# Turned order of scores and transposes, joined score moves, spread routing and constant products at the start of a fused attention, MoE, MoE kernel

**Trace summary.** One profiled execution on the slowest core, in us unless ns is written; L12 is line 12 of the kernel. 1 busy time (PEld: TensorE's weight loads), 2 busy tenths in 40 slices (PEclk: granted clock), 3 DMA queues, 4 the chain that ended last, 5 costly groups with the idle time before them and its releaser, 6 DMA issues.

```text
span 1279.8 us, 23007 instructions
## 1 busy us (share of the span) xinstructions
PE 1247.5 (97%) x8056; PEld 1167.1 (91%) x8056; DVE 713.7 (56%) x1759; ACT 550.2 (43%) x1220; POOL 644.3 (50%) x529
## 2 busy tenths in 40 slices
PE   7999999968999999999999999999999999999998
PEld 6999999968999999988989989988998998998996
DVE  8999999972222222687654534534544543543552
ACT  6787777765665543323223322312412421422320
POOL 6655557519888764545335334344443532533512
PEclk9999999998999999999999999999999999999999
DMA  4364433237665652011101101001011010110101
GB/s 123 114 191 143 143 100 127 85 98 253 167 172 190 185 171 67 34 34 66 34 33 67 33 33 66 33 33 66 33 53 45 33 66 33 33 66 33 33 0 68
DMA packets 72452, 107.26 MB, mean 84 GB/s; under 512 B 7206, under 2 KB 38758, under 8 KB 72384
## 3 DMA queue, kind: packets, MB, share of 16 engines
q1 hardware_dynamic: 67792, 97.29, 23.3%
q10 hardware_dynamic: 2816, 4.72, 2.1%
q0 software_dynamic: 1776, 4.37, 0.9%
HBM read 94.92 MB, written 11.81 MB: 83 GB/s over the span
## 4 chain that ended last, share of the span: by engine, by line
PE 93%; DVE 3%; ACT 2%; issue 1%; DMA 1%; POOLq 0%; DVEq 0%; ACTq 0%
PE psum L1664 30%; PE psum L1711 26%; PE psum L1594 8%; PE psum L1577 7%; PE psum L1428 6%; PE psum L1438 6%; PE psum L1453 5%; PE psum L1653 2%; PE psum L1471 1%; ACT wsplit L696 1%; PE psum L1566 1%; DVE raw L980 1%; DVE acts L989 1%; ACT acts L696 0%; DVE small L980 0%
## 5 line engine op out<-in xcount | busy, mean ns | idle before, releaser
L1664 PE MATMUL psum<-wsplit,acts 128*128 128x512 f32 x1728 | 396.6, 390 | 0.0
L1664 PEld LDWEIGHTS psum<-wsplit,acts 128*128 128x128 f32 x1728 | 323.0, 188 | 66.1
L1711 PE MATMUL psum<-acts,wsplit 128*128 128x288 f32 x1800 | 260.9, 295 | 0.0
L1711 PEld LDWEIGHTS psum<-acts,wsplit 128*128 128x128 f32 x1800 | 247.2, 188 | 1.1
L653 POOL TENSOR_TENSOR wsplit<-raw,wsplit 128x512 fp32r<-128x512 f32 x64 | 85.9, 1365 | 297.8 <-ACT wsplit L696 297.8
L1392 DVE SCALAR_TENSOR_TENSOR x<-psum,eqr,x 128x512 f32<-128x512 f32 x126 | 94.6, 751 | 234.2 <-PE psum L1664 234.2
L643 POOL TENSOR_TENSOR wsplit<-raw,wsplit 128x512 fp32r<-128x512 f32 x109 | 140.1, 1323 | 139.6 <-ACT wsplit L696 139.6
L934 ACT ACTIVATE acts<-psum 128x288 fp32r<-128x288 f32 x240 | 92.2, 410 | 193.3 <-DVE psum L1358 118.3
L696 ACT ACTIVATE acts<-psum 128x384 fp32r<-128x384 f32 (+2 forms) x304 | 120.1, 448 | 115.8 <-PE psum L1594 56.0
L696 ACT ACTIVATE wsplit<-raw 128x512 fp32r<-128x512 f32 x301 | 169.6, 623 | 0.1
L941 ACT ACTIVATE raw<-psum 128x288 f32<-128x288 f32 x60 | 24.4, 407 | 299.8 <-PE psum L1711 299.8
(11 more groups left out here) (168 smaller groups left out, 1476.0 us busy)
## 6 DMA issues: line engine op xcount, KB each, us to landing
raw<-in_moe_w_dram SPq DMA_DIRECT2D x32, 1024.0 KB, 5.4
raw<-in_moe_w_dram SPq DMA_DIRECT2D x64, 512.0 KB, 4.2
raw<-in_k_dram SPq DMA_DIRECT2D x15, 576.0 KB, 3.7
raw<-in_q_dram SPq DMA_DIRECT2D x15, 576.0 KB, 3.9
raw<-in_v_dram SPq DMA_DIRECT2D x16, 288.0 KB, 4.5
slots_in<-zero SPq DMA_DIRECT2D x3, 1536.0 KB, 8.7
x<-slots_in ACTq DMA_DIRECT2D x7, 576.0 KB, 7.0
out_dram<-zero SPq DMA_DIRECT2D x3, 768.0 KB, 6.5
```

Of the source, the lines that this page charges most:

```text
L1664: last = mm(psum[:, bank, :], hs[a][:, l, tile * P:(tile + 1) * P], w2f[z][:, l, :], start=(l == 0 and (a, z) == (0, 0)), stop=(l == LF - ...
L1711: last = mm(psum[:, bank, 0:QN], w1f[a][:, x, cc, i * P:(i + 1) * P], src(z, cc), start=(not adds and cc == 0 and (a, z) == (0, 0)), stop= ...
```

**Timings so far.**

- median of 3 runs: 1281.7 us (1281.13 to 1282.16)
- the profiled execution's own time: 1281.55 us, span 1279.8 us
- TensorE, busy over the span: 1247.5 us (97%)
- VectorE: 713.7 us (56%)
- ScalarE: 550.2 us (43%)
- GpSimd: 644.3 us (50%)

**Computes.**

```python
# q, k, v: (2, 8, 1152, 64); w_gate (512, 8), w1 (8, 512, 1024), w2 (8, 1024, 512)
q_pool = q.reshape(B, H, S // 2, 2, D).mean(axis=3)            # 576 queries a head
scores = scale * np.matmul(q_pool, k.transpose(0, 1, 3, 2))
attn = np.exp(scores - np.max(scores, axis=-1, keepdims=True))
attn = attn / (np.sum(attn, axis=-1, keepdims=True) + 1e-09)
x = np.matmul(attn, v)  # then (B * S // 2, H * D) = (1152, 512)

logits = x @ w_gate; expert_idx = np.argmax(logits, axis=1)    # first MoE, capacity 288
# each expert takes its first 288 rows in order: disp, pos, keep
h = np.maximum(np.einsum('ecd,edf->ecf', disp, w1), 0.0)
y = np.einsum('ecf,efd->ecd', h, w2)
out[i] = gate_w[i] * y[expert_idx[i], pos[i]]                  # where keep[i], else 0

P = np.exp(logits - logits.max())                              # second MoE, on out
for _ in range(8):                                             # rows, columns, scale
    P /= P.sum(1, keepdims=True) + 1e-09; P /= P.sum(0, keepdims=True) + 1e-09; P *= N / E
out = sum(P[:, e:e + 1] * (np.maximum(x @ w1[e], 0.0) @ w2[e]) for e in range(E))
```

**Patch.** The scores of tile t+2 go ahead of the transposes of tile t on TensorE; the exponential of tile t+1 goes ahead of the high parts of tile t on ScalarE; both moves of tile t+2 go ahead of the low parts of tile t on VectorE. Three moves a tile become two, one of two chunks that lie in neighbouring PSUM banks and one of one chunk; the score banks become 0 to 3, the transposes' 4 to 6, the value products' 7. The transposes of the 64-query tile use 64 columns of the identity and not 128. Routing steps of the first batch move from head 9 to head 10, and one from head 10 to 11. TensorE runs 14 products of constants into the value bank as soon as the memsets of three constants are through, and then waits for the rest as before. The low parts of the first head's queries from column 256 on are made by GpSimd and not by VectorE.

```diff
--- before.py
+++ after.py
@@ -190,8 +190,10 @@
         rs, rsr, cs, csr, gm = keep[:, 0:NT], drop[:, 0:NT], held, base[:, 0:E], pos[:, 0:4]
         g11 = den[0:1, 0:1]
         psum = ctx.enter_context(nc.psum_tensor("psum", [P, 8, 512], F32))
-        BPT, TBANKS, BPV = 3, 3, 6
-        RING = (0, 1, 2, 7)
+        BPT, TBANKS, BPV = 4, 3, 7
+        RING = (0, 1, 2, 3)
+        MOVES = ((0, 2), (2, 1))
+        MOVES_LAST = ((0, 1), (1, 2))
         BTURN = RING[1]
         POS0 = QT * FD
         assert POS0 + QT * E <= 512
@@ -215,6 +217,7 @@
         k0_done = sem("k0_done")
         q0_hi = sem("q0_hi")
         q0_done = sem("q0_done")
+        q0_late = sem("q0_late")
         ks_done = sem("ks_done")
         misc_ready = sem("misc_ready")
         lgh_done = sem("lgh_done")
@@ -604,6 +607,14 @@
                     in_=token[0:w, n:n + 1], in_offset=None,
                     bounds_check=N - 1, oob_is_err=False).then_inc(owned, 16)
 
+            pool.wait_ge(consts, 21)
+            for a in (0, 1):
+                pool.wait_ge(q0_hi, 2 + a + 1)
+                if a:
+                    pool.wait_ge(q0_late, 1)
+                pool.tensor_tensor(qs[0][1][a * DH:(a + 1) * DH, QA:Q], q0raw[:, 0, QA:Q],
+                                   qs[0][0][0:DH, QA:Q].bitcast(F32), ALU.subtract).then_inc(q0_late, 1)
+            pool.wait_ge(q0_late, 2)
             for g in range(1, G):
                 split_head(g)
                 if SCALE0 <= g < SCALE0 + 3:
@@ -732,14 +743,14 @@
                         evac_ot(g - 1, 0)
                     if t == 2 and not first:
                         evac_ot(g - 1, 1)
+                    if not (last and t == QT - 1):
+                        exps(*ahead(g, v, t, 1))
                     for c in range(NC):
                         p_hi(g, v, t, c)
                         if c == 0 and t == QT - 1:
                             if first:
                                 act.wait_ge(consts, 21)
                             row_sums(g)
-                    if not (last and t == QT - 1):
-                        exps(*ahead(g, v, t, 1))
                     if g == CHOOSE0 and t == 3:
                         exp_gate(0)
                     if g == 2 and t == 0:
@@ -970,16 +981,20 @@
                 ins.then_inc(s, 1)
                 dve.wait_ge(s, count)
 
-            def move_scores(g, v, t, c):
+            def move_scores(g, v, t, i):
                 b = buf(v, t)
+                c, n = (MOVES if t < QT - 1 else MOVES_LAST)[i]
+                bank = s_bank(t, c)
+                assert s_bank(t, c + n - 1) == bank + n - 1
                 if c == 0 and not (is_first(g) and t < NP):
                     dve.wait_ge(pt_ready, SCH * g + NC * (t - NP + 1))
                 if c:
                     dve.wait_ge(s_moved, SCH * g + NC * t + c)
-                dve.wait_ge(s_ready, SCH * g + NC * t + c + 1)
-                nc.vector.tensor_scalar(prob[b][:, c * CH:(c + 1) * CH], psum[:, s_bank(t, c), 0:CH],
-                                        QSCALE, low[:, b, c - 1:c] if c else None, ALU.mult, ALU.min,
-                                        accum_out=low[:, b, c:c + 1]).then_inc(s_moved, 1)
+                dve.wait_ge(s_ready, SCH * g + NC * t + c + n)
+                nc.vector.tensor_scalar(prob[b][:, c * CH:(c + n) * CH].rearrange("p (a k) -> p a k", a=n),
+                                        psum[:, bank:bank + n, 0:CH],
+                                        QSCALE, low[:, b, 0:1] if c else None, ALU.mult, ALU.min,
+                                        accum_out=low[:, b, NC - 1:NC] if c else low[:, b, 0:1]).then_inc(s_moved, n)
 
             def p_lo(g, v, t, c):
                 r, col = gcol(t)
@@ -1016,29 +1031,29 @@
             def head(g, v):
                 first, last = is_first(g), is_last(g)
                 for t in range(QT):
+                    for i in (0, 1):
+                        if not (last and t >= QT - 2):
+                            move_scores(*ahead(g, v, t, 2), i)
+                    if g == CHOOSE0 and t == 1:
+                        mark_expert(0)
+                        gate_input(0)
+                    if g == PLACE0 and t == 0:
+                        one_hot(0)
+                    if g == PLACE0 and t == 1:
+                        slot_limit(0)
                     for c in range(NC):
                         p_lo(g, v, t, c)
-                        if not (last and t >= QT - 2):
-                            move_scores(*ahead(g, v, t, 2), c)
                         if t == 0 and c == 1 and not first:
                             row_sums(g - 1)
                     if t == TURN and not first:
                         scale_logits(g - 1)
                         scale_output(g - 1)
-                    if g == CHOOSE0:
-                        if t == 0:
-                            add_heads(lg[:, tiles(0), :], 0, NH)
-                            best_expert(0)
-                        elif t == 1:
-                            mark_expert(0)
-                            gate_input(0)
-                        elif t == 2:
-                            one_hot(0)
-                        elif t == 4:
-                            slot_limit(0)
+                    if g == CHOOSE0 and t == 0:
+                        add_heads(lg[:, tiles(0), :], 0, NH)
+                        best_expert(0)
                     if g == PLACE0 and t == TURN:
                         slot_number(0)
-                    if g == PLACE0 and t == QT - 1:
+                    if g == PLACE0 + 1 and t == 0:
                         scatter_index(0)
                     if g == PLACE0 and t == 1:
                         gate_weight(0)
@@ -1137,9 +1152,9 @@
                 nc.vector.tensor_tensor(ksp[0][DH:P, cs_], k0raw[:, cs_], ksp[0][0:DH, cs_].bitcast(F32),
                                         ALU.subtract).then_inc(k0_done, 1)
 
-            def q0_lo(i, cols):
+            def q0_lo(cols):
                 for a in (0, 1):
-                    dve.wait_ge(q0_hi, 2 * i + a + 1)
+                    dve.wait_ge(q0_hi, a + 1)
                     nc.vector.tensor_tensor(qs[0][1][a * DH:(a + 1) * DH, cols], q0raw[:, 0, cols],
                                             qs[0][0][0:DH, cols].bitcast(F32), ALU.subtract).then_inc(q0_done, 1)
 
@@ -1148,14 +1163,13 @@
                 nc.vector.tensor_tensor(q0raw[:, 0, cols], q0raw[:, 0, cols], q0raw[:, 1, cols],
                                         ALU.add).then_inc(q0_summed, 1)
             k0_lo(0)
-            q0_lo(0, slice(0, QA))
+            q0_lo(slice(0, QA))
             for c in range(1, NC):
                 k0_lo(c)
-            for c in range(NC):
-                move_scores(0, 0, 0, c)
-            q0_lo(1, slice(QA, Q))
-            for c in range(NC):
-                move_scores(0, 0, 1, c)
+            for i in (0, 1):
+                move_scores(0, 0, 0, i)
+            for i in (0, 1):
+                move_scores(0, 0, 1, i)
             dve.wait_ge(consts, 21)
             nc.vector.tensor_scalar(ebase16[:, :, :], ebase[:, :].unsqueeze(1).broadcast_to([P, QT, E]), 1.0 / P, None, ALU.mult).then_inc(lim_ready, 1)
             over_heads(head)
@@ -1410,7 +1424,10 @@
                 u = v % 2
                 if g == 0:
                     if t in (0, 2) and c == 0:
-                        pe.wait_ge(q0_done, 2 if t == 0 else 4)
+                        if t < 2:
+                            pe.wait_ge(q0_done, 2)
+                        else:
+                            pe.wait_ge(q0_late, 2)
                     if t == 0:
                         pe.wait_ge(k0_done, c + 1)
                 elif t == 0 and c == 0:
@@ -1434,9 +1451,11 @@
                 pe.wait_ge(exp_done, QT * g + t + 1)
                 if not (is_first(g) and m < TBANKS):
                     pe.wait_ge(pl_done, SCH * g + NC * t + c - TBANKS + 1)
+                w = qw(t)
                 for j in range(JC):
-                    last = nc.tensor.transpose(psum[:, BPT + m % TBANKS, j * P:(j + 1) * P],
-                                               prob[buf(v, t)][:, (c * JC + j) * P:(c * JC + j + 1) * P], ident[:, :])
+                    last = nc.tensor.transpose(psum[:, BPT + m % TBANKS, j * P:j * P + w],
+                                               prob[buf(v, t)][0:w, (c * JC + j) * P:(c * JC + j + 1) * P],
+                                               ident[0:w, 0:w])
                 last.then_inc(pt_ready, 1)
 
             VSTEPS = 2 * KJ
@@ -1511,13 +1530,16 @@
                 for t in range(QT):
                     nxt = not (last and t >= QT - 2)
                     for c in range(NC):
-                        turn_probs(g, v, t, c)
-                    for c in range(NC):
                         if nxt:
                             scores(*ahead(g, v, t, 2), c)
+                    for c in range(NC):
+                        turn_probs(g, v, t, c)
```

(3 more changed lines are left out.)

**Outcome.** Change in run time: -0.54%.

The changed kernel took 1274.5 us (median of 6 runs, 1274.28 to 1275.27), beside 1281.62 us for the kernel before in the same comparison: a ratio of 0.9946, 95% interval 0.9933 to 0.9958, or 7.1 us less. The profiled execution took 1274.39 us, its span was 1272.7 us.

What follows compares the result with a forecast made beforehand. In the attention TensorE was taken to set the pace, with VectorE close behind. The terms 2 + 2 + 1 + 1 = 6 us were taken as 5.2, giving 1276.5 us, range 1272.0 to 1281.0 us.

Steps and rivals of the forecast that it cites:

- 2 us for the steady heads: Steady attention heads: turned order closes only short gaps, counted as 2 us; one group's transpose weight loads waited 3.1 us.
- The narrow transposes save 0.01 us each: 64-query tile in the attention: 144 narrower transposes may save 0.01 us each, about 1 us.
- The start gives 2 us: Start of the attention: raised clock, freed VectorE and earlier exponential bring 2 us in sum, bounded by TensorE's idle 2.0 us.
- by the constant products 0.5: First score products: constant products raise TensorE's clock, worth up to 2 us, perhaps 0.5 counting because VectorE must finish splits.
- the freed VectorE and the exponential: First two tiles: VectorE loses 0.99 us of work; the earlier exponential lets the second tile's transposes, at 15.04 us, start earlier.
- counted with up to 0.99 us: First two tiles: VectorE loses 0.99 us of low query parts between their moves, GpSimd being idle then.
- Routing 1 us: Heads 9 and 10: routing costs TensorE 1.4 us of idle; spreading it and freed VectorE time should bring 1 us.
- The slower case: Every tile: low parts behind two long moves release transpose banks late, 0.05 us for 80 tiles, 1285.7 us; chance 0.06 slower.
- The 0.8 us taken off for VectorE's limit: Whole sum: the 6 us of gains was taken as 5.2 because VectorE remains near its limit.

**Why the prediction was right.**

The forecast was 1276.5 us with 1272.0 to 1281.0 and a chance of 0.77 for faster; the measured time is 1274.5 us. The main cause is the turned order together with the joined moves: with both undone and all else kept the kernel took 1279.93 us, 5.4 of the 7.1 us. Measured by the start of the ten weight loads that turn a head's output, once a head, these 5.4 us are 1.3 before the first such mark, 2.6 in the eleven distances of the steady heads and 1.5 in the three around the routing. In every steady head the order removes a wait of 0.19 us that TensorE had for ScalarE's exponential; in the heads with the routing the joined moves make VectorE's list of work shorter (with three moves in the turned order those distances take 51.65 us, with two 49.38).

- **TensorE sets the pace, so the order can only close short gaps; 2 us for the steady heads.** Right in kind and size. The output turns of neighbouring heads, 16.27 us apart before, were 16.06 apart with the order and joined moves but wide transposes: 0.21 us a head, 2.1 us over the eleven steady distances. The size was partly luck: the prediction took it from 3.1 us of waits of one of two groups of transposes; the other, whose tile lies in another buffer, had 2.2 us more, and some of both lay in the routing heads.
- **The narrow transposes save 0.01 us each, about 1 us.** The total was right, at most 1.3 us (with wide ones 1275.77), by the wrong reasoning. From their first load to the next product's load nine narrow ones take 0.71 us and not 1.04, 0.04 us each; but TensorE stands still for 0.25 us ahead of them, which leaves 0.07 us a head. With the middle chunk of each head's last tile wide, 16 of 48 chunks, the kernel took 1280.18 us, 5.7 more: each change of the number of rows costs, and the form pays only when it is entered once.
- **The start gives 2 us, by the constant products 0.5, by the freed VectorE and the exponential the rest.** The first output turn came 1.33 us earlier. No part brought this alone. Without the constant products it came 1.15 us later (and the kernel took 1276.31 us, 1.8 more); with them, but with the order of before and three moves, it came at 39.24 us, where the kernel before had 39.29. So the order was needed as well. Taking the low query parts from VectorE, counted with up to 0.99 us, was worth 0.5 us or nothing (1275.01 without, with runs that reach 1274.4): GpSimd's split of the second head ended at 20.73 us and the second head's scores could not start before. GpSimd was idle where the prediction called it so, but it did not follow what GpSimd's next task holds back.
- **Routing 1 us.** The three distances around the routing fell by 1.97 us, twice that. The joined moves alone are worth 2.3 us there. With the routing steps left in place the kernel took 1277.05 us and those distances 52.24 us, longer than the 51.35 of the kernel before; but two of its VectorE operations took 2.0 us longer than elsewhere, TensorE waited 1.6 us for what stood behind them and then ran 3.4 us at a granted clock of 0.50. Whether the spreading is always needed, or was in an execution of this kind, is open.
- **The slower case, late transpose banks behind two long moves,** did not come in the steady heads (15.99 us with two moves, 15.98 with three). A loop of that kind came where the joined moves stood in the old order, at 1324.8 us.

The stretches thus sum to 6.3 us, 3.0 in the steady heads, 1.3 at the start and 2.0 in the routing, where the prediction's terms were 3, 2 and 1: the total of 6 came out well because one term was too large and another too small. The 0.8 us taken off for VectorE's limit was not needed.

The parts don't add up one by one, since they need each other. ScalarE's new order alone on the kernel before gave 1394.32 us, and the joined moves in the old order 1324.8 us; in each a loop of two engines waiting for each other closed. Of the time after the last mark, 0.8 us of the 7.1, no run tells the cause; that stretch varies by as much between kernels whose code is the same there.

**What to carry to other kernels.**

When three engines pass tiles around, turn the order on all of them in one step, and write down for each operation what stands ahead of it on its own queue: the loop that opens when only one is turned cost 9% here, while the full turn gained. Where an engine shows 100% busy, measure a repeated mark, here one output turn a head, since 0.2 us a head was invisible in the busy share. When a step is moved back and the kernel slows down by more than its work, look in that profile for single operations that took longer than before and for a lower granted clock, before the whole difference is put down to the step. A narrower operation is worth its saving less the cost of entering and leaving its shape, so do all of them in one stretch.

**What the hardware showed that was not expected.**

Going from weight loads of 128 rows to loads of 64 rows cost TensorE a gap here: 0.25 us ahead of nine transposes that save 0.33 us by themselves, and about 0.3 us for one further pair of changes. The Trainium skill says in TensorEngine Tiling (Array Packing), Key Properties: "Changing tiling mode (not just tile) drains the TensorE". The gap of 0.25 us would fit, if loads of 64 rows among loads of 128 are such a change; that the gap is this drain, and not something else that goes with the number of rows, no run here shows.

The first 12 score products of the kernel before took about 350 ns each and later ones 167 (6 in 1.00 us of loads), about the ratio of the two levels of 1.2 and 2.4 GHz, while the profile's granted clock says 1.00 for the first 11 us of either kernel. The trace tells why: its first clock record, at the full level, is at 12.3 us in the kernel before, at 6.4 us in the kernel after and at 15.1 us in the kernel without the constant products, and ahead of it the column shows 1.00 without a record. In the kernel after, the record falls within the 5.8 us of constant products, and the loads of the first two score products took 0.30 us. So at the start the pace of the products told what the clock column didn't.

Two small VectorE operations of the routing on 128x40 elements took 1.37 and 1.05 us in the kernel after with its routing steps where they were before; in the kernels before and after the same two took 0.20 us each:

```profile
162.79 0.19 DVE L1090 TENSOR_TENSOR eqr<-lg,st 128x40 f32<-128x40 f32 x1
163.01 1.37 DVE L1091 TENSOR_TENSOR eqr<-eqr,rk 128x40 f32<-128x40 f32 x1
164.42 1.05 DVE L1124 TENSOR_TENSOR tmp<-lg,st 128x40 f32<-128x40 f32 x1
```

With the one ahead of them they held the next move back by 2.6 us (162.79 to 165.40), 2.0 us more than at 0.20 us each. TensorE waited, and its granted clock then fell from 1.00 to 0.50 for 3.4 us. Why they are slow there was not tried.
